# Low parts of the weights on GpSimd, and a new order of the start and of layer 2, in a two-layer kernel behind chunked attention

**Trace summary.** One profiled execution on the slowest core, in us unless ns is written; L12 is line 12 of the kernel. 1 busy time (PEld: TensorE's weight loads), 2 busy tenths in 40 slices (PEclk: granted clock), 3 DMA queues, 4 the chain that ended last, 5 costly groups with the idle time before them and its releaser, 6 DMA issues.

```text
span 849.5 us, 12487 instructions
## 1 busy us (share of the span) xinstructions
PE 836.3 (98%) x5111; PEld 705.1 (83%) x5111; DVE 567.5 (67%) x1005; ACT 347.5 (41%) x617; POOL 0.7 (0%) x6
## 2 busy tenths in 40 slices
PE   8899999999999999999999999999999999999997
PEld 7899888888888888888889988888888888888886
DVE  4987444554436434445568997778777877787775
ACT  3564222322223222333345564446444544455443
POOL 0000000000000000000000000000000000000000
PEclk9999999999999999999999999999999999999999
DMA  5663111111111000003320100000000000001001
GB/s 186 212 226 111 38 39 38 38 38 38 39 38 38 17 22 13 1 25 100 99 75 1 51 25 0 1 1 30 20 1 1 23 27 1 1 0 50 1 1 50
DMA packets 13017, 36.45 MB, mean 43 GB/s; under 512 B 1696, under 2 KB 2208, under 8 KB 12960
## 3 DMA queue, kind: packets, MB, share of 16 engines
q1 hardware_dynamic: 12960, 35.66, 12.3%
HBM read 30.93 MB, written 4.72 MB: 42 GB/s over the span
## 4 chain that ended last, share of the span: by engine, by line
PE 88%; DVE 8%; ACT 2%; DMA 1%; issue 0%; DVEq 0%; ACTq 0%
PE sums L359 14%; PE pre L339 14%; PE pre L341 14%; PE pre L340 14%; PE sums L361 14%; PE sums L360 14%; PE pre L310 1%; PE pre L368 1%; DMA area<-w_out_dram 1%; DVE down_lo L548 1%; PE pre L292 1%; DVE g_lo L625 1%; DVE area L658 1%; DVE area L665 1%; PE pre L284 1%; DVE up_lo L548 1%
## 5 line engine op out<-in xcount | busy, mean ns | idle before, releaser
L359 PE MATMUL sums<-g_hi,down_hi 128*128 128x512 f32 (+1 forms) x640 | 237.8, 372 | 4.5 <-DVE g_lo L619 2.5
L339 PE MATMUL pre<-x_hi,up_hi 128*128 128x512 f32 (+1 forms) x640 | 237.2, 371 | 1.1 <-DVE x_lo L553 0.8
L361 PE MATMUL sums<-g_hi,down_lo 128*128 128x512 f32 (+1 forms) x640 | 235.5, 368 | 0.0
L360 PE MATMUL sums<-g_lo,down_hi 128*128 128x512 f32 (+1 forms) x640 | 235.5, 368 | 0.0
L341 PE MATMUL pre<-x_hi,up_lo 128*128 128x512 f32 (+1 forms) x640 | 235.5, 368 | 0.0
L340 PE MATMUL pre<-x_lo,up_hi 128*128 128x512 f32 (+1 forms) x640 | 235.4, 368 | 0.0
L609 DVE TENSOR_TENSOR area<-area 128x512 f32<-128x512 f32 (+1 forms) x80 | 51.0, 638 | 179.7 <-ACT area L452 179.6
L359 PEld LDWEIGHTS sums<-g_hi,down_hi 128*128 128x128 f32 x640 | 120.6, 188 | 27.0 <-DVE g_lo L625 3.1
L339 PEld LDWEIGHTS pre<-x_hi,up_hi 128*128 128x128 f32 x640 | 120.6, 189 | 21.0 <-issue 1.6
L452 ACT ACTIVATE area<-pre 128x512 f32<-128x512 f32 (+1 forms) x80 | 44.3, 554 | 228.4 <-PE pre L341 228.4
L341 PEld LDWEIGHTS pre<-x_hi,up_lo 128*128 128x128 f32 x640 | 120.7, 189 | 20.2
(11 more groups left out here) (55 smaller groups left out, 582.9 us busy)
## 6 DMA issues: line engine op xcount, KB each, us to landing
area<-qk_dram SPq DMA_DIRECT2D x17, 512.0 KB, 4.2
area<-w_in_dram SPq DMA_DIRECT2D x16, 512.0 KB, 3.5
area<-w_out_dram SPq DMA_DIRECT2D x16, 512.0 KB, 3.6
area<-v_dram SPq DMA_DIRECT2D x17, 256.0 KB, 4.5
out_dram<-acts SPq DMA_DIRECT2D x16, 256.0 KB, 2.5
acts<-qk_dram SPq DMA_DIRECT2D x1, 512.0 KB, 4.6
out_dram<-acts SPq DMA_DIRECT2D x4, 128.0 KB, 1.9
acts<-v_dram SPq DMA_DIRECT2D x1, 256.0 KB, 5.1
```

What stands on the lines that cost most here:

```text
L339: nc.tensor.matmul(y, w_hi, xh, start=d == 0, stop=False)
L359: nc.tensor.matmul(y, w_hi, gh, start=f == 0, stop=False)
L360: nc.tensor.matmul(y, w_hi, gl, start=False, stop=False)
L361: last = nc.tensor.matmul(y, w_lo, gh, start=False, stop=f == KF - 1)
```

**Starting point.**

- median of 3 runs: 850.97 us (849.35 to 851.62)
- profiled execution: time, span: 851.34 us, 849.5 us
- TensorE busy: 836.3 us, 98% of the span
- VectorE, ScalarE, GpSimd busy: 567.5, 347.5, 0.7 us
- first matmul of layer 1: at 19.95 us
- split of the first 512 tile, after the small tile's steps: from 75.1 us
- from issue to landing: q and k of a unit, a piece of w_in: 4.2, 3.5 us (medians)

**Reference program.**

```python
scores = scale * np.matmul(q_c, k_c.transpose(0, 1, 2, 4, 3))     # chunks of 64 x 64
attn = np.exp(scores - np.max(scores, axis=-1, keepdims=True))
attn = attn / (np.sum(attn, axis=-1, keepdims=True) + 1e-09)
x = np.matmul(attn, v_c)                    # then 2304 tokens x 512
# layer 1
r = np.maximum(x @ w_in, 0.0)
x = (s * (r * r) + b) @ w_out               # s and b are single numbers
# layer 2
h = x @ w2_in
sp = np.where(h > 20.0, h, np.log1p(np.exp(np.minimum(h, 20.0))))
y = (h * np.tanh(sp)) @ w2_out
```

**Change tried.** GpSimd, which stood idle, makes the low parts of all 32 pieces in place of VectorE. The raw pieces of layer 1 have six slots (four of them in columns of the activations that are written later), and the order of the first pieces and loads is another. The warm-up has 9 matmuls in place of 18 and the fillers between the early attention steps are other counts; the second unit's transpose and the scores of the third unit come earlier. In layer 1 VectorE computes s*r*r in one operation, ScalarE adds the bias as it rounds, and VectorE adds it again in the subtraction. Layer 2 takes the small tile last.

```diff
--- before.py
+++ after.py
@@ -24,13 +24,13 @@
 PIECES = KF // 2
 SCALE = 1.0 / HEAD_DIM ** 0.5
 EPS = 1e-9
-WARM_UP = 18
-HOLD = 6
+WARM_UP = 9
 LAG1, LAG2 = 2, 3
 
 
 TILES = [(0, 256)] + [(256 + 512 * i, 512) for i in range(4)]
 NT = len(TILES)
+LAYER2_ORDER = [1, 2, 3, 4, 0]
 MAXTOK = max(n for _, n in TILES)
 EARLY = 2
 
...
@@ -50,16 +50,15 @@
 
 
 
-PIECE_ORDER = [("in", 0), ("out", 0), ("in", 1)]
+PIECE_ORDER = [("in", 0)]
 SPLIT_AT = {}
-for _f in range(KF - 2):
-    if _f % 2 == 0 and _f // 2 + 2 < PIECES:
-        SPLIT_AT[0, _f] = len(PIECE_ORDER)
-        PIECE_ORDER.append(("in", _f // 2 + 2))
-    if _f % 2 == 1:
-        SPLIT_AT[0, _f] = len(PIECE_ORDER)
-        PIECE_ORDER.append(("out", _f // 2 + 1))
-SPLIT_BEFORE = 3
+for _f in range(KF - 1):
+    SPLIT_AT[0, _f] = len(PIECE_ORDER)
+    if _f % 2 == 0 and _f // 2 + 1 < PIECES:
+        PIECE_ORDER.append(("in", _f // 2 + 1))
+    else:
+        PIECE_ORDER.append(("out", _f // 2))
+SPLIT_BEFORE = 1
 FIRST_OF_LAYER2 = len(PIECE_ORDER)
 for _f in range(2, KF):
     if _f % 2 == 0:
...
@@ -76,7 +75,10 @@
                {p: i for i, p in enumerate(PIECE_ORDER) if i >= FIRST_OF_LAYER2}]
 assert len(PIECE_ORDER) == 4 * PIECES
 
-RAW_SLOT = [i % 2 if i < FIRST_BESIDE_MISH else 1 for i in range(len(PIECE_ORDER))]
+
+RAW_SLOTS = 6
+RAW_SLOT = [i % RAW_SLOTS if i < FIRST_OF_LAYER2 else i % 2 if i < FIRST_BESIDE_MISH else 1
+            for i in range(len(PIECE_ORDER))]
 RAW_ROUND = [RAW_SLOT[:i + 1].count(RAW_SLOT[i]) for i in range(len(PIECE_ORDER))]
 RAW_BEFORE = [max((j for j in range(i) if RAW_SLOT[j] == RAW_SLOT[i]), default=None)
               for i in range(len(PIECE_ORDER))]
...
@@ -116,19 +118,23 @@
         att_words = 4 * half
         raw_at = 2 * MAXTOK + att_words
         area = sb("area", [P, raw_at + 2 * raw_words])
-        raw = area[:, raw_at:].rearrange("p (s n) -> p s n", s=2)
+        spare = TOKENS - (RAW_SLOTS - 2) * 2 * P
+        raw = [area[:, raw_at + i * raw_words:raw_at + (i + 1) * raw_words].rearrange("p (d n) -> p d n", d=KD)
+               for i in range(2)]
+        raw += [acts[:, :, spare + i * 2 * P:spare + (i + 1) * 2 * P] for i in range(RAW_SLOTS - 2)]
...
@@ -224,7 +232,7 @@
                 src = {"in": (w1_in, w2_in), "out": (w1_out, w2_out)}[kind][i >= FIRST_OF_LAYER2]
                 if RAW_BEFORE[i] is not None:
                     sp.wait_ge(w_split, RAW_BEFORE[i] + 1)
-                sp.dma_start(raw[:, RAW_SLOT[i], :], src[j, :, :]).then_inc(raw_loaded[RAW_SLOT[i]], 16)
+                sp.dma_start(raw[RAW_SLOT[i]], src[j, :, :, :]).then_inc(raw_loaded[RAW_SLOT[i]], 16)
 
             def store(T, d):
...
@@ -233,13 +241,16 @@
 
             load_qk(0, 0)
             load_qk(1, 1)
+            load_piece(0)
             load_v(0, 0)
             load_v(1, 1)
-            load_piece(0)
+            load_qk(EARLY)
             load_piece(1)
+            load_piece(2)
             sp.dma_start(s_col[:, :], gate_scale).then_inc(cols_loaded, 16)
             sp.dma_start(b_col[:, :], gate_bias).then_inc(cols_loaded, 16)
-            load_qk(EARLY)
+            for i in range(3, RAW_SLOTS):
+                load_piece(i)
             load_v(EARLY)
             for i in range(SPLIT_BEFORE):
                 for j in LOADS_AFTER[i]:
...
@@ -266,6 +277,17 @@
             nc.gpsimd.affine_select(out=ident[:, :], in_=ident[:, :], compare_op=ALU.not_equal, fill=1.0,
                                     base=0, pattern=[[-1, P]], channel_multiplier=1).then_inc(ident_done, 1)
 
+            def w_lo(i):
+                kind, j = PIECE_ORDER[i]
+                pool.wait_ge(w_hi_done, i + 1)
+                hi, lo = ((up_hi, up_lo) if kind == "in" else (down_hi, down_lo))
+                hi = hi[:, j, :, :].rearrange("p a n -> p (a n)").rearrange("p (d n) -> p d n", d=KD).bitcast(F32)
+                lo = lo[:, j, :, :].rearrange("p a n -> p (a n)").rearrange("p (d n) -> p d n", d=KD)
+                nc.gpsimd.tensor_tensor(lo, raw[RAW_SLOT[i]], hi, ALU.subtract).then_inc(w_split, 1)
+
+            for i in range(len(PIECE_ORDER)):
+                w_lo(i)
+
         @block.tensor
         def _(pe):
...
@@ -369,18 +393,19 @@
 
             pe.wait_ge(warm_zero, 1)
             hold_clock(WARM_UP)
-            for k in range(EARLY):
-                att_scores(k, k)
-                hold_clock(2 if k < EARLY - 1 else HOLD + 3)
+            att_scores(0, 0)
+            hold_clock(2)
+            att_scores(1, 1)
+            hold_clock(16)
             pe.wait_ge(ident_done, 1)
             att_transpose(0, 0)
-            hold_clock(HOLD - 1)
+            hold_clock(3)
             att_values(0, 0)
+            att_transpose(1, 1)
+            hold_clock(5)
+            att_values(1, 1)
+            att_scores(EARLY, 0)
             hold_clock(2)
-            att_transpose(1, 1)
-            hold_clock(HOLD - 1)
-            att_values(1, 1)
-            hold_clock(HOLD)
             for T in range(2 * NT):
                 lag = LAG1 if T < NT else LAG2
                 for f in range(KF):
@@ -388,7 +413,7 @@
                     up(T, f)
                     if step in VALUES_AT:
                         att_values(VALUES_AT[step])
-                    if step in SCORES_AT:
+                    if step > 0 and step in SCORES_AT:
                         att_scores(SCORES_AT[step])
                     if T == NT and f < LAG2:
                         if f < LAG1:
...
@@ -456,7 +482,8 @@
                 if n >= 2:
                     act.wait_ge(down_done, n - 1)
                 w = width(n // KF)
-                nc.scalar.activation(g_hi[:, n % 2, 0:w], hidden[:, n % 2, 0:w], ACT.Copy).then_inc(g_hi_done, 1)
+                nc.scalar.activation(g_hi[:, n % 2, 0:w], hidden[:, n % 2, 0:w], ACT.Identity,
+                                     bias=b_col[:, 0:1]).then_inc(g_hi_done, 1)
 
             def mish_hi(n):
                 act.wait_ge(gate_done, n + 1)
...
@@ -476,6 +503,9 @@
                 m = n - KF * NT
                 w = width(n // KF)
                 den, inv = mish_den[:, m % 2, 0:w], mish_inv[:, m % 2, 0:w]
+                if m == 0:
+
+                    act.wait_ge(w_split, FIRST_BESIDE_MISH)
                 act.wait_ge(den_done, m + 1)
                 nc.scalar.activation(inv, den, ACT.Ln).then_inc(ln_done, 1)
                 act.wait_ge(ln_done, m + 1)
...
@@ -484,13 +514,12 @@
             act.preload_act_table_set("natural_log_exp_and_others")
             att_exp(0, 0)
             att_exp(1, 1)
+            w_hi(0)
             att_copy(0, 0)
-            w_hi(0)
             x_hi_early(0)
             att_copy(1, 1)
             x_hi_early(1)
-            w_hi(1)
-            w_hi(2)
+            act.wait_ge(cols_loaded, 32)
             for T in range(NT):
                 for f in range(KF):
                     step = KF * T + f
@@ -504,11 +533,13 @@
                     if f == LAG1 - 1 and T > 0:
                         y_out(T - 1, 0)
                         y_out(T - 1, 2)
+                    if T == 0 and (T, f) in SPLIT_AT:
+                        w_hi(SPLIT_AT[T, f])
                     if step in SOFTMAX_AT:
                         att_exp(SOFTMAX_AT[step])
                     if step in TRANSPOSE_AT:
                         att_copy(TRANSPOSE_AT[step])
-                    if (T, f) in SPLIT_AT:
+                    if T > 0 and (T, f) in SPLIT_AT:
                         w_hi(SPLIT_AT[T, f])
             gate_hi(KF * NT - 1)
             exp_step(KF * NT)
...
@@ -539,14 +570,6 @@
 
         @block.vector
         def _(dve):
-            def w_lo(i):
-                kind, j = PIECE_ORDER[i]
-                dve.wait_ge(w_hi_done, i + 1)
-                hi, lo = ((up_hi, up_lo) if kind == "in" else (down_hi, down_lo))
-                hi = hi[:, j, :, :].rearrange("p a n -> p (a n)").bitcast(F32)
-                lo = lo[:, j, :, :].rearrange("p a n -> p (a n)")
-                nc.vector.tensor_tensor(lo, raw[:, RAW_SLOT[i], :], hi, ALU.subtract).then_inc(w_split, 1)
-
             def split_x(T):
                 for d in range(KD):
...
@@ -603,21 +626,19 @@
                         dve.wait_ge(down_done, KF * (T + 1))
                     nc.vector.tensor_copy(acts[:, d, cols_of(T)], sums[:, d, 0:width(T)]).then_inc(y_dve, 1)
 
-            def square(n):
+
+            def scaled_square(n):
                 h = hidden[:, n % 2, 0:width(n // KF)]
                 dve.wait_ge(relu_done, n + 1)
-                nc.vector.tensor_tensor(h, h, h, ALU.mult).then_inc(square_done, 1)
-
-            def gate(n):
-                h = hidden[:, n % 2, 0:width(n // KF)]
-                dve.wait_ge(square_done, n + 1)
-                nc.vector.tensor_scalar(h, h, s_col[:, 0:1], b_col[:, 0:1], ALU.mult, ALU.add).then_inc(gate_done, 1)
+                nc.vector.scalar_tensor_tensor(out=h, in0=h, scalar=s_col[:, 0:1], in1=h,
```

(53 more changed lines are left out.)

**Outcome.** The kernel needs nearly the same time, 0.22% more.

The changed kernel takes 852.66 us (median of 12 runs, 852.23 to 855.0); beside it the kernel before took 851.1 us. The ratio is 1.0022, with a 95% interval of 1.0013 to 1.0031: 0.2% slower, 1.6 us by the medians and 1.9 us by the ratio, where 4.1 us less were forecast. The profiled execution took 852.49 us, its span is 850.7 us.

What follows compares the result with a forecast made beforehand. TensorE, hardly ever idle from 75 to 480 and 492 to 833 us, was taken as the bound, so only the edges could change: -2.9 - 0.7 + 0.6 - 1.1 - 0.6 + 0.6 = -4.1 us, giving 846.8 us, range 843.8 to 850.5.

Steps and rivals of the forecast that it cites:

- layer 1 start 2.9 us sooner: Start: nine fewer warm-up matmuls give about 1.5 us, shorter fillers and the earlier second transpose about 1.4 us more.
- The scores of the third attention unit: Start: these scores, 0.69 us, move from layer 1 into the waiting time before it, a gain of 0.7 us.
- one wait of TensorE, 2.54 us: First tile, 25 to 28 us: idle blamed on the second piece's late low part; taken as 0.6 us worse with GpSimd.
- The prediction's estimate of that length, 2.4 us: Low part on GpSimd: 1.96 times VectorE's 1.23 us by the Trainium skill, an estimate that left the sum the same.
- The rival named in the prediction: First tile: GpSimd over 3.45 us a piece paces it; at 4.0 us, 9 us longer, 856 us; chance of slower 0.12.
- The entry into layer 2: 480 to 492 us: 1.08 us of TensorE idle goes, since the small tile is no longer there; 1.1 us gained.
- outputs beside the small tile: End of layer 2: outputs of a 512 tile beside a 256 tile may cost 0.6 us.
- the shorter end: End of kernel: with a chain over 256 columns, the 1.38 us of idle and the tail shrink by about 0.6 us.
- One operation less on VectorE in layer 1: From 75 to 480 us: buys nothing, since TensorE never stands still for long there.

**Why the prediction was wrong.**

The main cause of the measured outcome is the first tile of layer 1: 62.01 us in place of 56.11, a loss of 5.9 us that eats the 2.4 us won at the start and the 2.3 us won in layer 2, and a little more. In this tile TensorE stood idle for 7.91 us in place of 3.68, and 6.3 us of them were waits for low parts of the weights. These come late because the change rounds each piece two steps later than before. A second part of the change makes as large a loss by itself: while GpSimd subtracts, it reads SBUF and so holds up operations of VectorE. Six kernels separate the two; the number in brackets is the first tile in the profiled execution, in us like the time of the kernel (median):

| | pieces split late, as changed | split two steps earlier, as before |
|---|---|---|
| GpSimd makes the low parts | 852.66 (62.01) | 854.85 (62.40) |
| GpSimd fills as long, reads nothing (low parts left out) | 850.97 (63.44) | 845.14 (55.56) |
| VectorE makes the low parts | 857.91 (69.01) | 843.3 (53.38) |

The kernel before took 850.8 to 851.4 us beside them, and two of the profiled executions were about 2 us off their medians (852.45 at the top right, 852.75 in the middle left), so differences of a microsecond or two in the brackets mean little.

Down the right column: GpSimd's reading costs 854.85 - 845.14 = 9.7 us, its length of about 2.5 us, beside VectorE's, 1.8 us at the most. Along the rows without GpSimd's reading: the later splitting costs 5.8 us with the fills and 14.6 us with VectorE. The two losses do not add up, since either one is enough: in the changed kernel, taking GpSimd's hold away wins 1.7 us, of which layer 1's earlier start is 1.2, and TensorE still waits 7.2 us for low parts. Restoring the early order alone wins nothing (2.2 us slower): TensorE waits for no low part any more, but 9.3 us for results of VectorE that GpSimd holds up. Only with both undone does the rest of the change show its worth, 843.3 us, 0.8% less than the kernel before.

Point by point:

- The prediction had layer 1 start 2.9 us sooner by a shorter warm-up and shorter fillers. It was right in mechanism: 2.38 us. About 1 us more was lost to a hold, one addition of VectorE that took 1.51 in place of 0.17 us beside GpSimd's first subtraction: in the four kernels in which GpSimd only fills, or makes no low parts, layer 1 began between 16.3 and 16.5 us.
- The scores of the third attention unit did move ahead of layer 1, as the prediction had it. No run shows their 0.7 us apart.
- For the first tile the prediction looked at one wait of TensorE, 2.54 us, blamed it on the low part of the second piece, and took it as 0.6 us worse, the only term for a loss in that tile. This is the step that failed; the tile lost 5.9 us. The wait was misread: TensorE had waited for VectorE's result of the first step, which stood in VectorE's order behind the low part of a later piece, the third of w_in. That wait went. The wait for the second piece, 2.57 us, is a new one, and that the two are equally long is luck. Behind the new one the granted clock was 0.75 in the mean of 6.8 us: the up step after it took 2.70 and the down step 1.80 us, beside 1.44 each at full clock, 1.6 us in all.
- The order of splitting was not followed to the pieces after the second. Each piece is rounded two steps later than before; for the fourth piece of w_out rounding began 7.1 us ahead of its use and now begins 3.6 us ahead. Relu, bias, rounding and subtraction take 4.2 us, TensorE has 2.9 us of other work, and it waits 1.48 us. There are four such further waits, 3.7 us in all.
- The subtraction was treated as work moved from a full engine to an idle one, priced by its own length. The prediction's estimate of that length, 2.4 us, was good: 2.47 us in the mean. The Trainium skill (GPSIMD Engine Reference, 3.1) gives 1.96 times VectorE's time, and the trace agrees, 2.47 beside 1.22 us. What was not asked is what VectorE can do meanwhile. In the first tile of the changed kernel its squares took 1072 ns in the mean, and 482 ns in the kernel where GpSimd only writes. The Trainium skill states this (SBUF — State Buffer, "Who interferes with whom"): an operation of VectorE with two inputs in SBUF contends with one of GpSimd that reads SBUF, and the second to issue waits until the first is done. The traces agree: operations with two inputs in SBUF that began during a subtraction of GpSimd lasted beyond its end (one of 0.48 us took 2.58), a square with one input in PSUM took 480 ns, and with fills in place of the subtraction the others ran undisturbed.
- The rival named in the prediction was a GpSimd that needs over 3.45 us for a piece and so paces the first tile. It did not come: GpSimd was busy 37 of the tile's 62 us.
- The entry into layer 2 was to give 1.1 us, outputs beside the small tile to take 0.6 us, and the shorter end to give 0.6 us: 1.1 us together. Measured: 2.3 us. The entry came as forecast: from layer 2's first matmul to 492 us TensorE had 1.31 us of idle time before and has none now. The 0.6 us for outputs beside the small tile did not come; there is no wait in that tile ahead of its last two down steps. The end gave next to nothing, so that term was mis-sized: two waits of 1.00 and 0.46 us beside 0.95 and 0.42 before, and 2.96 us after the last matmul beside 3.06. About 1 us of the 2.3 is TensorE's busy time in layer 2, 400.50 in place of 401.46 us, and why it fell stays open.
- One operation less on VectorE in layer 1 bought nothing in the tiles of 512, as predicted: the four tiles took 366.20 beside 366.22 us.

That the later splitting and GpSimd's hold each make a loss of this size is shown by the kernels in the table. In the changed kernel it is the later splitting that TensorE meets, in its waits for low parts. How the 5.9 us would divide between the two can't be said, since either alone is enough for them.

**What to carry to other kernels.**

Work given to an idle GpSimd is not free for VectorE: count, for as long as GpSimd reads, each of VectorE's operations with two inputs in SBUF as held, and follow what waits behind VectorE. When a change moves the order of preparation, take for each item the time from its making to its first use, before and after, not for the first item alone. And when undoing one part makes matters worse, undo the suspects in pairs: of two causes that hide each other, neither shows alone.

**What the runs showed of the hardware.**

- GpSimd subtracts 128x1024 fp32 in 2.35 to 2.89 us (mean 2.47), VectorE in 1.22 us; a fill of 128x1024 on GpSimd takes 0.95 us, one of 128x512 0.53 us.
- Even an addition over 128x8 elements was held on VectorE until GpSimd was done, 1.51 us in place of 0.17, and it was also held in part beside fills (519 ns in the mean with the early order). A reduction of 128x512 beside GpSimd kept its 0.67 us.
- The fused square with a scale from a column of 128x1 takes 480 ns for 256 columns, the plain product it replaces 420 ns.
- TensorE's wait of 2.57 us in the changed kernel was followed by a granted clock of 0.75 in the mean of the next 6.8 us; one of 2.54 us in the kernel before was followed by a granted clock of 1.00.
